# Block 0's probabilities transposed on TensorE instead of VectorE

**Trace summary.** How to read it: one execution, slowest core, us unless ns; L and a number is a source line. 1 busy time by engine, 2 the same in 40 slices (tenths; PEclk the granted TensorE clock), 3 DMA queues, 4 the chain that set the end, 5 groups by cost and what they waited for, 6 DMA issues and landing times.

```text
span 1421.2 us, 21286 instructions
## 1 busy us (share of the span) xinstructions
PE 1404.8 (99%) x8256; PEld 1152.1 (81%) x8256; DVE 987.1 (69%) x1620; ACT 717.0 (50%) x1166; POOL 0.3 (0%) x5
## 2 busy tenths in 40 slices
PE   6999999999999999999999999999999999999998
PEld 5778888888888888888888888888888888888887
DVE  7777666676876767767677543367878878767775
ACT  5677756666767667676666554230202020144442
POOL 0000000000000000000000000000000000000000
PEclk9999999999999999999999999999999999999999
DMA  7721202222424223223322265552534434977773
GB/s 289 244 91 46 75 23 75 96 108 80 149 83 148 104 82 134 112 97 121 117 105 97 80 251 193 178 173 96 191 113 152 160 118 163 327 274 255 249 249 128
DMA packets 91221, 206.92 MB, mean 146 GB/s; under 512 B 8944, under 2 KB 10992, under 8 KB 90352
## 3 DMA queue, kind: packets, MB, share of 16 engines
q1 hardware_dynamic: 86640, 195.07, 38.9%
q10 hardware_dynamic: 4480, 10.49, 2.1%
HBM read 121.63 MB, written 83.89 MB: 145 GB/s over the span
## 4 chain that ended last, share of the span: by engine, by line
PE 97%; DVE 1%; DMA 1%; ACT 1%; issue 0%; DVEq 0%; SPq 0%
PE banks L678 32%; PE banks L679 31%; PE banks L680 31%; PE banks L737 2%; PE banks L718 1%; DMA raw<-w_out 0%; DVE weights L1259 0%; DMA raw<-w 0%; ACT L1010 0%; DVE stats L1288 0%; ACT weights L949 0%; ACT r_buf L1010 0%; DVE g_buf L1380 0%; DVE stats L1299 0%; DVE weights L1267 0%
## 5 line engine op out<-in xcount | busy, mean ns | idle before, releaser
L678 PE MATMUL banks<-x_parts,weights 128*128 128x512 f32 x868 | 342.1, 394 | 1.5 <-DVE g_buf L1380 1.4
L680 PE MATMUL banks<-x_parts,weights 128*128 128x512 f32 x868 | 338.1, 390 | 0.0
L679 PE MATMUL banks<-x_parts,weights 128*128 128x512 f32 x868 | 338.0, 389 | 0.0
L678 PE MATMUL banks<-hidden_parts,weights 128*128 128x512 f32 x692 | 269.3, 389 | 0.1
L679 PE MATMUL banks<-hidden_parts,weights 128*128 128x512 f32 x692 | 269.2, 389 | 0.0
L680 PE MATMUL banks<-hidden_parts,weights 128*128 128x512 f32 x692 | 269.2, 389 | 0.0
L678 PEld LDWEIGHTS banks<-x_parts,weights 128*128 128x128 f32 x868 | 162.9, 188 | 39.3 <-DVE g_buf L1380 2.3
L680 PEld LDWEIGHTS banks<-x_parts,weights 128*128 128x128 f32 x868 | 163.0, 188 | 34.1
L679 PEld LDWEIGHTS banks<-x_parts,weights 128*128 128x128 f32 x868 | 163.0, 188 | 32.6
L1380 DVE TENSOR_TENSOR g_buf<-r_buf,banks 128x512 f32<-128x512 f32 x144 | 99.0, 688 | 94.0 <-ACT r_buf L1010 91.8
L678 PEld LDWEIGHTS banks<-hidden_parts,weights 128*128 128x128 f32 x692 | 129.9, 188 | 27.6 <-issue 0.5
(11 more groups left out here) (132 smaller groups left out, 1669.3 us busy)
## 6 DMA issues: line engine op xcount, KB each, us to landing
ready_weights<-ready_unit SPq DMA_DIRECT2D x48, 512.0 KB, 2.7
kq_buf<-kq SPq DMA_DIRECT2D x34, 512.0 KB, 4.3
weights<-ready_weights SPq DMA_DIRECT2D x32, 512.0 KB, 3.2
x_raw<-u_ops SPq DMA_DIRECT2D x56, 256.0 KB, 3.4
raw<-u_ops SPq DMA_DIRECT2D x56, 256.0 KB, 3.8
x_raw<-x_ops SPq DMA_DIRECT2D x19, 512.0 KB, 4.1
v_buf<-vT SPq DMA_DIRECT2D x34, 256.0 KB, 3.6
weights<-ready_weights ACTq DMA_DIRECT2D x16, 512.0 KB, 6.8
```

Of the source, the lines that this page charges most:

```text
L678: nc.tensor.matmul(out, w_h, x_h, start=first, stop=False)
L679: nc.tensor.matmul(out, w_h, x_l, start=False, stop=False)
L680: return nc.tensor.matmul(out, w_l, x_h, start=False, stop=last)
```

**Old kernel.**

| what | before |
|---|---|
| median time | 1423.38 us (1423.32 to 1423.84, 3 runs) |
| the profiled execution: its time, its span | 1423.01 us, 1421.2 us |
| TensorE busy | 1404.8 us, 99% of the span |
| VectorE busy | 987.1 us, 69% |
| ScalarE busy | 717.0 us, 50% |
| share of the chain that ended last | PE 97%, DVE 1%, DMA 1%, ACT 1% |
| granted TensorE clock | 9 tenths or more of full speed in all 40 slices |
| first pair of block 0, transposes on VectorE | 25.95 us to 28.47 us, five instructions |

**Computes.**

```python
scores = scale * np.matmul(q_c, k_c.transpose(0, 1, 2, 4, 3))    # chunks of 64
attn = softmax(scores)                                           # over the last axis
out = np.matmul(attn, v_c)
x = out.transpose(0, 2, 1, 3).reshape(4608, 512)

h = x @ w_in                     # 512 x 2048
x = (h * np.cos(h)) @ w_out      # 2048 x 512

a, b = x @ w1, x @ w2            # 512 x 1024 each
return (a * b @ w3) @ w_out2     # 1024 x 1024, 1024 x 512
```

**Modification.** For block 0 alone, the transposes of the probabilities leave VectorE. TensorE does, for each pair of heads, 16 matmuls of 64x64 with the probabilities as weights and an identity as the moving operand, before the fold step that `TRANSPOSES_AT` names. ScalarE then copies the two halves of the result from PSUM to SBUF. The identity is made once by GpSimd. The other eight blocks keep the transposes on VectorE.

```diff
+            nc.gpsimd.memset(ident[:], 0.0).then_inc(ident_zeroed, 1)
...
-                pe.wait_ge(probs_t, 4 * b + j + 1)
+                if b == 0:
+                    pe.wait_ge(first_probs_t, j + 1)
+                else:
+                    pe.wait_ge(probs_t, 4 * b + j - 3)
+
+            def transposes_waits(j):
+                if j == 0:
+                    pe.wait_ge(ident_ready, 1)
+                pe.wait_ge(probs, j + 1)
+
+            def transposes(j):
+                for n in range(CB):
+                    cols = slice(n * CHUNK, (n + 1) * CHUNK)
+                    for e in range(2):
+                        part = slice(CHUNK * e, CHUNK * (e + 1))
+                        m = nc.tensor.matmul(banks[j % 2][e][part, cols], E[j % 2][part, cols], ident[part, :],
+                                             start=True, stop=True)
+                m.then_inc(first_probs_mm, 1)
...
-
+                    if step == TRANSPOSES_AT[j]:
+                        transposes(j)
...
+                        if step + 1 == TRANSPOSES_AT[j]:
+                            transposes_waits(j)
...
+            def copy_first_probs(j):
+                act.wait_ge(first_probs_mm, j + 1)
+                positive(act, attn_mm, j - 1)
+                for e in range(2):
+                    part = slice(CHUNK * e, CHUNK * (e + 1))
+                    m = nc.scalar.copy(pT[j % 2][part], banks[j % 2][e][part])
+                m.then_inc(first_probs_t, 1)
...
+                    if step == TRANSPOSES_AT[j]:
+                        copy_first_probs(j)
...
-                    if step == TRANSPOSES_AT[j]:
-                        transpose_blocks(0, j)
-                        for e in range(2):
-                            transpose_others(0, j, e)
```

More of the change, by code:

```diff
@@ L217, in build @@
         half_pi = sb("half_pi", [P, 1], F32)
+        ident = sb("ident", [P, CHUNK], F32)
         PS = ctx.enter_context(nc.psum_tensor("banks", [P, 8, 512], F32))
@@ L245, in build @@
         blocks_t = sem("blocks_t")
+        ident_zeroed = sem("ident_zeroed")
+        ident_upper = sem("ident_upper")
+        ident_ready = sem("ident_ready")
+        first_probs_mm = sem("first_probs_mm")
+        first_probs_t = sem("first_probs_t")
         probs_t = sem("probs_t")
@@ L671, in _ @@
             nc.gpsimd.memset(half_pi[:], math.pi / 2).then_inc(const_ready, 1)
+            nc.gpsimd.memset(ident[:], 0.0).then_inc(ident_zeroed, 1)
+            pool.wait_ge(ident_zeroed, 1)
+            nc.gpsimd.affine_select(out=ident[:], in_=ident[:], compare_op=ALU.not_equal, fill=1.0, base=0,
+                                    pattern=[[-1, CHUNK]], channel_multiplier=1).then_inc(ident_upper, 1)
+            pool.wait_ge(ident_upper, 1)
+            nc.gpsimd.affine_select(out=ident[:], in_=ident[:], compare_op=ALU.not_equal, fill=1.0, base=-CHUNK,
+                                    pattern=[[-1, CHUNK]], channel_multiplier=1).then_inc(ident_ready, 1)
         @block.tensor
@@ L1288, in shift @@
                 nc.vector.tensor_reduce(heads(stats[:, i, 0, :]), score_banks[i], AX_X, ALU.max).then_inc(row_max, 1)
-                positive(dve, probs_t, freed(b, j))
+                if b == 0:
+                    positive(dve, first_probs_t, j - 1)
+                elif (b, j) == (1, 0):
+                    dve.wait_ge(first_probs_t, PAIRS)
+                else:
+                    dve.wait_ge(probs_t, 4 * b + j - 4)
                 dve.wait_ge(row_max, u + 1)
@@ L1324, in transpose_others @@
                 i, u = buffers(b, j), 4 * b + j
-                dve.wait_ge(blocks_t, u + 1)
+                dve.wait_ge(blocks_t, u - 3)
                 nc.vector.transpose(quarter(pT[i], e, 1, 0), quarter(E[i], e, 0, 1))
```

**Outcome.** About level: a run takes 0.17% more time than it did.

The changed kernel takes 1426.0 us (median of 20 runs, 1425.26 to 1426.6); the kernel before, beside it, 1423.66 us (20 runs, 1423.11 to 1424.15). The ratio is 1.0017, 95% interval 1.0011 to 1.0023: 2.34 us slower, or 0.16%, with an interval that reaches a little past 0.2%. The profiled execution took 1425.58 us, with a span of 1423.8 us.

What follows compares the result with a forecast made beforehand. TensorE bounds the kernel nearly everywhere, most of the prologue included. Three batches add 3.0 us, one fits a gap, waits return 1.0 us and the remaining gap some 0.5 us: about +1.5 us, so 1424.8 us, range 1422.6 to 1427.2 us.

Steps and rivals of the forecast that it cites:

- the likeliest class: Whole kernel: time within 0.2% of the kernel before, chance 0.80, against 0.04 for faster and 0.16 for slower.
- the mechanism: Prologue: TensorE, the bounding engine, gains four batches of small matmuls, partly paid by a gap and by removed VectorE waits.
- The sum of +1.5 us: Prologue: three batches add 3.0 us, waits give back 1.0 us, the remaining gap some 0.5 us; about 0.1% slower.
- VectorE's relief would give back little: Prologue: about 10 us of transposes leave VectorE, but TensorE regains only 0.80 us plus 0.2 us of waits.
- 0.2 us allowed for later ones: Later in the prologue: short TensorE waits on VectorE disappear, an allowance of 0.2 us.
- TensorE's wait of 1.53 us, which ended at 25.48 us, stands for weights and would not go: Before the fold step at 25.48 us: TensorE's 1.53 us wait is for weights, not transposes, and is not removed.
- this wait would swallow the first batch and some 0.5 us more: The 1.53 us gap: the first pair's matmuls fit into it; the second batch's fold step uses some 0.5 us more.
- a batch costs 1.0 us: TensorE, prologue: each batch of 16 small matmuls on two diagonal quadrants takes 1.0 us; the attention batch takes 0.62 us.
- The way to a faster kernel that the prediction named: Prologue: batches cost only 0.6 us each and relieved VectorE removes all 2.33 us of waits, giving about 1422.5 us.

**Why the prediction was right in its sign and too small in its size.**

The prediction was 1424.8 us, in a range of 1422.6 to 1427.2 us, with a chance of 0.80 for a change within 0.2%. The kernel measured 1426.0 us, 2.34 us slower than before. The range, the likeliest class and the mechanism held, the class narrowly: 0.16% measured, with an interval up to 0.23%. The sum of +1.5 us was too small by some 0.8 us. Of the 1.2 us between 1424.8 and 1426.0, some 0.3 us is the kernel before itself, whose median was 1423.38 us ahead of the prediction and 1423.66 us beside the changed kernel.

The main cause of the measured outcome: TensorE bounds the prologue, where it folds two weight matrices into one in 16 steps, and the change gives it four batches of 16 small matmuls, one for each pair of heads, of which the last two stand where it had no idle time. They lengthen the stretches between its fold steps by 1.31 and 0.92 us. The first two, some 2.6 us at the same price, are paid by 1.24 us of an earlier wait that they fill and 1.32 us of waits that VectorE's relief removes. With only the last two batches on TensorE the kernel took 2.39 us more than before; with only the first two, 0.20 us more.

- That VectorE's relief would give back little: right. With the TensorE batches left out, VectorE relieved and ScalarE copying, the kernel was 1.07 us faster than before, not 10 us, although some 10 us of transposes had left VectorE. The prediction counted 1.0 us of waits: 0.80 us that the trace showed, and 0.2 us allowed for later ones without naming any. In the changed kernel the trace shows 1.32 us: 1.01 us around the first pair's transposes, and 0.31 us at a later step, where ScalarE had been late because VectorE was.
- That TensorE's wait of 1.53 us, which ended at 25.48 us, stands for weights and would not go: right. Without any batch it was still 1.52 us. VectorE splits those weights from 24.83 us on, ahead of the transposes in its own order (they began at 25.95 us), so work taken out behind them can't bring them forward.
- That this wait would swallow the first batch and some 0.5 us more: a little too hopeful. The stretch with the first two batches grew by 1.38 us. At the third batch's price of 1.31 us, two of them are 2.62 us, so 1.24 us of the gap were used where the prediction counted 1.5 us. A part of it went to new waits: ahead of each of these two batches TensorE now stops for the probabilities, and two fold matmuls start 0.52 and 0.31 us apart there (20.24 to 20.76, 24.65 to 24.96) in place of 0.23 us.
- That a batch costs 1.0 us: this is the term that was mis-sized. It started from the attention's batch, saw that the transposes use two quadrants instead of four, and allowed too little for that. A batch costs 1.31 us between two fold steps and 0.92 us right behind an attention batch; three of one kind and one of the other make 4.85 us where the prediction had 4.0 us. With the same matmuls spread over all four quadrants a batch itself fell from 1.15 to 0.69 us, its price between two fold steps from 1.31 to 0.86 us, and the kernel to 1424.38 us, 0.89 us above the kernel before. So using two quadrants cost some 0.46 us a batch; without that, the estimate of 1.0 us would have been ample.
- The sum with the measured terms is 4.85 - 1.24 - 1.32 = 2.29 us, beside 2.34 us measured. The 1.24 us is itself taken from the stretches, so the sum shows the size of each term and does not check them apart.
- The way to a faster kernel that the prediction named needed batches of 0.6 us each and an end to all of the 2.33 us of waits. Neither came: the batches were longer, and the wait for weights would have stayed. Its figure of 1422.5 us does not follow from these terms either: the 2.33 us contain the gap that the first batch was to fill, and once that gap is gone all four batches have to be paid, 2.4 us less 2.33 us, which leaves the time as before.

The Trainium skill bears on the mis-sized step: "TensorEngine Tiling (Array Packing)", sections "Tile-to-Partition Mapping" and "Key Properties", gives the array four independent 64x64 tiles, each fixed by its input and its output partitions. The traces agree: only the output partitions were changed, and the batch went from 1.15 to 0.69 us.

**What to carry to other kernels.**

Work moved off a busy engine is worth only the waits that it caused on the engine that bounds the kernel; look at each of them, and at what stands ahead of the moved work in the program order, before counting its busy time. Work moved onto the bounding engine costs its full time wherever that engine has no idle time to fill, so price it place by place: here the first two of four equal batches were paid by idle time and by the waits that went with them, and the two others were the whole loss, 2.39 us with those alone. Check which quadrants of the array small matmuls use before their price is taken from another batch of the same size: here two quadrants took 1.15 us where four took 0.69 us.

**What the runs showed of the hardware.**

Sixteen 64x64 float32 matmuls on the two diagonal quadrants took 1.15 us. With the same operands on four quadrants they took 0.69 us: a factor of 1.67, not 2. One matmul's own recorded duration was alike in both, 221 and 224 ns.

A batch of small matmuls cost less where small matmuls already ran. Directly behind another batch of 64x64 matmuls it added 0.92 us, between two fold steps 1.31 us, a difference of 0.39 us; spread over four quadrants it added 0.46 and 0.86 us, a difference of 0.40 us. So in these two cases this part does not depend on how long the batch is. The Trainium skill, "TensorEngine Tiling (Array Packing)", section "Key Properties", says that a change of tiling mode drains TensorE. The two differences agree with that, but no run here separated the drain from other causes.
